# Row placement products in the one-pass format

## The diff under test

The one-hot table and the group totals are written as float32r, by the instructions that wrote them before. The three constant tables (the strict triangle `before`, `ones`, the group triangle `tri`) are loaded into other places of the on-chip memory; ScalarE copies them once, in the first batch at step 12 of 15 of the second half, into float32r tables. The two products of `rank_a` and three of the four of `rank_b` read the float32r tables. The fourth product of `rank_b`, with `run`, stays in float32, and so do the products of the transform.

```diff
-        onehot = sb("onehot", [P, N2, E])
+        onehot = sb("onehot", [P, N2, E], F32R)
-        tri = sb("tri", [TH * E, 2, (N2 + 1) * E])
-        tot = sb("tot", [TH * E, 2, P])
+        tri_r = sb("tri_r", [TH * E, 2, (N2 + 1) * E], F32R)
+        tot = sb("tot", [TH * E, 2, P], F32R)
...
+        before = part("before", [P])
+        ones = part("ones", [P])
+        tri = part("tri", [2, (N2 + 1) * E])[0:TH * E]
...
             def rank_a(b):
                 pe.wait_ge(r_step, (b + 1) * R_STEPS + R_CHOICE)
-                pe.wait_ge(d_tab, 16 * 4)
+                pe.wait_ge(d_tabr, 1)
...
-                              onehot[:, h * TH:(h + 1) * TH, :].rearrange("p t e -> p (t e)"), ones[:],
+                              onehot[:, h * TH:(h + 1) * TH, :].rearrange("p t e -> p (t e)"), ones_r[:],
...
-                    mm(o, tot[:, h, :], tri[:, h, :], start=(h == 0), stop=False)
-                mm(o[:, 0:N2 * E], before[:], onehot.rearrange("p t e -> p (t e)"), start=False, stop=False)
+                    mm(o, tot[:, h, :], tri_r[:, h, :], start=(h == 0), stop=False)
+                mm(o[:, 0:N2 * E], before_r[:], onehot.rearrange("p t e -> p (t e)"), start=False, stop=False)
                 mm(o, ones[0:1, :], run.unsqueeze(1).to_broadcast([1, N2 + 1, E]), start=False, stop=True
...
+            def rank_tables():
+                act.wait_ge(d_tab, 16 * 4)
+                copy(before_r[:], before)
+                copy(ones_r[:], ones)
+                copy(tri_r[:], tri).then_inc(d_tabr, 1)
...
                 for st in range(NK + 2):
+                    if b == 0 and st == NK - 1:
+                        rank_tables()
                     if st < NK and st % 2 == 0:
                         copy_ab(act, copy, st, b).then_inc(ab_ready[0], 1)
...
-                link(v.tensor_tensor(place3[:], onehot[:], at_, ALU.mult))
+                link(v.tensor_tensor(place3[:], onehot[:].bitcast(F32), at_, ALU.mult))
```

More of the change, by code:

```diff
@@ L150, in fft_moe_channel_mix @@
         ident = sb("ident", [P, P])
-        before = sb("before", [P, P])
-        ones = sb("ones", [P, P])
+        before_r = sb("before_r", [P, P], F32R)
+        ones_r = sb("ones_r", [P, P], F32R)
         iota = sb("iota", [P, P])
@@ L320, in fft_moe_channel_mix @@
         d_tab = sem("d_tab")
+        d_tabr = sem("d_tabr")
         d_zrow = sem("d_zrow")
```

## The computation

```python
X = np.fft.fft(np.fft.fft(x, axis=1), axis=2).real          # 4 x 3072 x 256
idx = np.argmax(xn @ en.T / tau, axis=1)                     # one of 8 experts per row
for e in range(8):
    mask = idx == e
    out[mask] = gate_w[mask, None] * (np.maximum(x[mask] @ w1[e], 0) @ w2[e])
# then k = relu(xk @ w_k); v = (k * k) @ w_v; out = sigmoid(xr @ w_r) * v
```

## Baseline

| | |
|---|---|
| time, median of 3 | 1431.73 us (1430.53 to 1431.88) |
| the profiled execution: its time / its span | 1430.73 us / 1428.8 us |
| TensorE busy (PE) | 1397.3 us, 98% |
| VectorE busy (DVE) | 1088.5 us, 76% |
| ScalarE busy (ACT) | 872.4 us, 61% |
| GpSimd busy (POOL) | 253.0 us, 18% |
| chain of waits, by engine | PE 93%, DVE 3%, DMA 2%, ACT 1% |
| mean granted TensorE clock | 0.992 |

### One profiled run, no edit

The page is one execution under the profiler, slowest core; times in us unless marked ns, Lnnn a source line. Parts: engine busy times, 40 slices in busy tenths (PEclk is TensorE's granted clock), DMA queues, the critical chain, the costliest instruction groups (busy, mean ns, idle before and its releaser), DMA issues.

```text
span 1428.8 us, 27303 instructions
## 1 busy us (share of the span) xinstructions
PE 1397.3 (98%) x9048; PEld 1276.8 (89%) x9048; DVE 1088.5 (76%) x1815; ACT 872.4 (61%) x1687; POOL 253.0 (18%) x225
## 2 busy tenths in 40 slices
PE   8999999999999999999999979999999999999998
PEld 7988889999999999999999958888888888888886
DVE  5788887877777777777777568878787888878784
ACT  2665576666766666666666555656565656666563
POOL 2154657541411111111111100000000000000000
PEclk9999999999999999999999989999999999999999
DMA  8334488998757777777767223121221213131301
GB/s 245 87 101 131 145 260 281 305 336 276 226 189 236 227 224 220 220 222 227 235 223 241 75 45 59 31 52 36 42 46 32 56 29 59 29 59 29 59 15 30
DMA packets 208343, 201.49 MB, mean 141 GB/s; under 512 B 189641, under 2 KB 191543, under 8 KB 199672
## 3 DMA queue, kind: packets, MB, share of 16 engines
q1 hardware_dynamic: 197336, 175.18, 43.3%
q0 software_dynamic: 9888, 25.28, 5.3%
q10 hardware_dynamic: 1056, 0.26, 0.1%
HBM read 160.44 MB, written 42.06 MB: 142 GB/s over the span
## 4 chain that ended last, share of the span: by engine, by line
PE 93%; DVE 3%; DMA 2%; ACT 1%; issue 1%; SPq 0%; POOL 0%; ACTq 0%; POOLq 0%; DVEq 0%
PE ps L631 84%; PE ps L659 3%; PE ps L699 3%; PE ps L684 1%; PE ps L685 1%; DMA we_raw<-w_e 1%; DVE zu L1177 1%; DVE zv L1177 1%; DMA xin<-x 0%; ACT square L841 0%; DMA moe<-yo,meta 0%; DMA xm<-moe 0%; DVE we L1152 0%; ACT we L822 0%; PE ps L622 0%
## 5 line engine op out<-in xcount | busy, mean ns | idle before, releaser
L631 PE MATMUL ps<-x_split,w_split 128*128 128x512 f32 x1440 | 333.2, 391 | 11.3 <-DVE x_split L1297 11.3
L631 PEld LDWEIGHTS ps<-x_split,w_split 128*128 128x128 f32 x1440 | 272.2, 189 | 68.4 <-issue 11.5
L631 PE MATMUL ps<-we,ht 128*128 128x256 f32 x2640 | 326.1, 282 | 0.0
L631 PE MATMUL ps<-xgt,we 128*128 128x256 f32 x2640 | 322.2, 281 | 1.5 <-DVE xgt L1163 1.5
L631 PEld LDWEIGHTS ps<-we,ht 128*128 128x128 f32 x2640 | 320.7, 188 | 0.5 <-DVE ht L1233 0.3
L631 PEld LDWEIGHTS ps<-xgt,we 128*128 128x128 f32 x2640 | 317.0, 189 | 1.9 <-issue 1.9
L1152 DVE TENSOR_TENSOR we<-we_raw,we 128x1024 fp32r<-128x1024 f32 x220 | 264.3, 1222 | 14.6 <-ACT we L822 14.0
L631 PE MATMUL ps<-k_split,w_split 128*128 128x512 f32 x1152 | 265.0, 389 | 0.0
L1233 DVE SCALAR_TENSOR_TENSOR ht<-ps,ht 128x512 fp32r<-128x512 f32 x220 | 146.4, 686 | 144.5 <-ACT ht L883 144.5
L631 PEld LDWEIGHTS ps<-k_split,w_split 128*128 128x128 f32 x1152 | 216.2, 188 | 44.9
L822 ACT CAST we<-we_raw 128x1024 fp32r<-128x1024 f32 x220 | 225.4, 1049 | 0.4 <-DMA we_raw<-w_e 0.3
(11 more groups left out here) (131 smaller groups left out, 1082.9 us busy)
## 6 DMA issues: line engine op xcount, KB each, us to landing
we_raw<-w_e SPq DMA_DIRECT2D x55, 2048.0 KB, 8.3
xg<-rows SPq DMA_DIRECT2D x220, 64.0 KB
out<-yc SPq DMA_DIRECT2D x96, 128.0 KB, 2.7
xm<-moe SPq DMA_DIRECT2D x94, 128.0 KB, 2.8
xin<-x SPq DMA_DIRECT2D x15, 768.0 KB, 6.2
rows<-tailc SPq DMA_DIRECT2D x9, 258.0 KB
moe<-yo,meta POOLq DMA_INDIRECT x110, 4.1
rows<-xr,pos POOLq DMA_INDIRECT x96, 2.8
```

The lines of the kernel that those rows point to most:

```text
L631: ins = mm(o, a(i), b_(k), start=first_ and n == 0, stop=last_ and n == 2)
```

## Measured

New time over old: 0.9975, so close to no change.

| | before | after |
|---|---|---|
| time, median | 1430.88 us (17 runs) | 1427.18 us (17 runs) |
| ratio, 95% interval | | 0.9975 (0.9968 to 0.9982) |
| the profiled execution: time / span | 1430.73 / 1428.8 us | 1429.21 / 1427.4 us |
| TensorE busy, records | 1397.3 us, 9048 | 1395.8 us, 9028 |
| ScalarE busy | 872.4 us | 873.4 us |

The change saves 3.6 us, with an interval of 2.6 to 4.6 us. Measured once more beside other kernels it saved 2.9 us (ratio 0.998, 0.9971 to 0.9989). The 20 records that are gone are the second records of five products in four batches. The spans of the two traces differ by 1.4 us alone: the traced execution of the kernel after was the longest of its seventeen, and its mean granted clock is 0.990 beside 0.992 before.

A forecast was written before the change was run, and what follows sets the result against it. TensorE was taken to set the pace where the change acts and in later stages: 1431.7 - 3.7 (products, four batches) + 0.7 (table copies) = 1428.7 us, with a range of 1427.3 to 1432.3 us.

The forecast's parts named there:

- Gain per batch: Products for the places on TensorE's chain: five one-record products at 0.11 us take 0.55 us instead of 1.48, 0.93 us less.
- Four times this gain: All four batches: each gains the same 0.93 us, 3.7 us in all, lasting to the end as later stages are TensorE-bound.
- VectorE's slack for the chunk behind the places: After the places: VectorE waits 1.94 us for the next chunk, so it is no obstacle to starting that chunk earlier.
- The table copies: ScalarE, before a copy for which TensorE already waits 0.57 us: 128 + 128 + 400 columns cost about 0.7 us, fully on the path.
- The rival, that narrow products run at the rate of float32: Places' products: 0.22 us at 128 columns, 0.35 at 200, almost no gain, copies remain, 1432.4 us; chance two in five.

## Looking back

### Why the prediction was right

The time fell by 3.6 us, measured again by 2.9 us; the forecast was 3.0 us less, to 1428.7 us, from a gain of 3.7 us and a cost of 0.7 us. It gave 1427.3 to 1432.3 us as its range, from a level of 1431.7 us. The median of 1427.2 us lies a tenth of a microsecond below that range and the measured difference, taken from the same level, inside it. The forecast gave a time within 0.2% of before more weight (0.52) than one faster by more (0.42); the measurements, 0.25% and 0.20%, stand at that border. The main cause is that five products per batch are issued as one pass instead of two: they stood on TensorE's chain, and the stretch between the same products of two batches fell from 42.98 to 42.10 us. The terms, one by one:

- **Gain per batch, forecast 0.93 us, measured 0.88 us where all of it counts.** The forecast priced each new product at 0.11 us. In the chain of waits the two counting products take 0.15 us and the three others 0.34 us, where they took 0.44 and 1.04 us, and the transform products behind them take 0.10 us more. So the five were somewhat cheaper than the forecast's 0.55 us and it left out what follows them; these two errors nearly cancel, which was luck. With the counts alone in one pass a batch got 0.18 us shorter, with the others alone 0.68 us. At the full clock one product takes 0.118 us at 200 columns that pass and 0.113 us at 96, and with 96 instead of 128 columns of weights 0.087 us: loading the weights is the floor and the columns that pass hardly matter. The Trainium skill, page "TensorE: Matmul & The Clock Gate", section "LDWEIGHTS (loading the stationary operand)", gives a weight load as the number of its columns over 1.2, in ns. As an estimate by it, 128 columns take 107 ns. The traces agree within 6 to 11% as to how often a product comes, 113 to 118 ns; the profile's record of one such load lasts 191 ns.
- **Four times this gain, forecast 3.7 us, measured 3.3 us.** Two batches gave 0.88 us, and the products in the expert stage 0.86 us: from the stage's first product to the first behind the places it took 30.68 us before and 29.82 us after (30.68 and 29.74 us in a second pair of traces). In the batch between them, only 0.64 us came through. That the gain is the same in every batch is the step that failed, though by little. The forecast had looked at VectorE's slack for the chunk behind the places in one batch (1.94 us) and took it for all. In this batch VectorE sends its one-hot table and the chunk's `zv` later, and once the counting products were shorter TensorE had to wait 0.21 us for it; with the counts alone in one pass this batch gained nothing.
- **The table copies, forecast 0.7 us on the path, measured 0.80 us.** The forecast took them at a rate of 1049 ns for 1024 columns, without what each of three copies costs by itself. TensorE's wait there was 0.57 us without copies, 1.37 us with them and 2.19 us with them made twice. That they would be on the path in full was read rightly from that wait.
- **The rival, that narrow products run at the rate of float32** (0.35 us for 200 columns, and a time of 1432.4 us), had two chances in five in the forecast. It is out: 0.118 us at 200 columns.

The terms as measured are 0.88 + 0.88 + 0.64 + 0.86 - 0.80 = 2.5 us. The first comparison's interval, 2.6 to 4.6 us, begins just above this, the second's, 1.6 to 4.1 us, holds it. Whether some tenths of a microsecond more come from elsewhere is open. The forecast had a larger gain and a smaller cost than these terms, so that its 3.0 us lie between the two measured times is partly luck. The first 50 us are no place to look for it with one trace of each kernel. In the same kernel, unchanged, the second transform began at 28.04 us once and at 27.16 us once, and with small changes anywhere up to 30.57 us, as TensorE's clock was low in one part or another. Both traces of the changed kernel have a mean clock of 0.990 and show executions well above its median, of 1429.2 and 1430.1 us.

That the forecast of 1428.7 us lies above the 1427.2 us measured is partly the level: the kernel before had a median of 1431.7 us in the three runs that were known and 1430.9 us in seventeen.

With the copies moved to a place of the next batch where ScalarE idles, TensorE's wait is back at 0.57 us, which takes 0.8 us off the path. The kernel took 2.7 us less than before (1.3 to 4.3), and in its trace a wait of 0.30 us for VectorE in the expert stage, not there in the others with late copies, took part of it back. With bfloat16 besides, which holds these small whole numbers exactly too, the kernel took 4.0 us less than before (ratio 0.9972, 0.9963 to 0.9982). These 0.8 us are seen in the traces and not in the times.

### What to carry to other kernels

Price a small product by its records, not by its columns: with 128 columns of weights each float32r record cost 0.11 to 0.12 us here from 96 to 200 columns, a float32 one 0.178 us at 200 (0.71 us for four), so that a change from two records to one halved the price or better, and narrowing the moving operand brought nothing. Setup work that a change needs (here three copies, 0.8 us) cost its full length in front of an instruction that the bounding engine already waits for, and nothing 3 us later, where its own engine idles. When a gain is smaller than the scatter of the times, take the distance between the same two instructions in both traces; in the transform stage it repeated here within 0.05 us in kernels with the same products, while the times scattered by 3 us and more. Check each batch by itself, since the slack of one is not that of the next, and take a second trace before a stretch with waits for another engine is added up: the expert stage's stretch lost 0.3 and 0.7 us to such a wait in two traces and nothing in the others.

### What the hardware showed that I had not expected

- TensorE's clock fell in a row of narrow products although the engine had no gap. With rows of 96 one-pass products of 32 to 200 columns put in, the granted clock fell from 1.00 to 0.50 two to five microseconds into each row, during the products of 64 or 96 columns, and stayed there to the row's end, and the price of one doubled, from 0.112 us to 0.215 us for any width from 128 to 200 columns. In float32 it fell as well and came back within the row. What makes it fall isn't shown. Around the kernel's own five products, and around rows of twelve, the clock is 1.00.
- A float32r weight load takes as long as a float32 one (0.191 us against 0.190 us in the rows of the totals), a bfloat16 one 0.096 to 0.113 us. The Trainium skill, page "TensorE: Matmul & The Clock Gate", section "Weight-path perf modes — Fast Weight Load (FWL) and DoubleRow", says that the fast load is on with 128 weights and a dtype other than FP32. The traces agree for bfloat16, and they put float32r with float32.
